# Earlier sums in chunk 0, reordered pairs, and the lower halves of the second blocks on GpSimd

## The diff under test

The program, with its arithmetic, stays; order, places and one engine change.

- In chunk 0 the load of piece 16 is issued before that of piece 15, and the modality and bias loads after pieces 18 and 19. GpSimd no longer waits for piece 12 to clear the list before the last four weight sums; it clears it after them. It adds the rows of chunk 1 after the last sum. ACT makes the upper part of a sum ahead of the cosine of its block. The first four sums are made one block later.
- The sum of the pair that comes first (m = 4) is written into its ring place directly by ACT and DVE, and is stored from there.
- In the pairs DVE does its third quarter addition earlier, and the lower parts of the next chunk's rows later; ACT copies the fourth part ahead of `make_whole`. The logits quota is the same in every chunk.
- In chunks 1 to 4 GpSimd makes `g_lo` of each second block `b`, which DVE made before.

```diff
         SUMMED = (5, 7, 9, 11, 16, 17, 18, 19)
-        SUM_AT = {2: 0, 4: 1, 6: 2, 8: 3, 10: 4, 11: 5, 12: 6, 13: 7}
-        QUOTA = [(2 if c > 1 else 0, 2, 5, 5, 5, 5, 5, 3) if c < NCH - 2 else (2 if c == NCH - 2 else 0, 2, 6, 6, 6, 6, 6, 0)
-                 for c in range(1, NCH)]
-        LOGITS_BY = list(itertools.accumulate(q for row in QUOTA for q in row))
+        SUM_AT = {3: 0, 5: 1, 7: 2, 9: 3, 10: 4, 11: 5, 12: 6, 13: 7}
+        QUOTA = (0, 2, 6, 6, 6, 6, 6, 0)
+        LOGITS_BY = list(itertools.accumulate(QUOTA * (NCH - 1)))
...
             return j + 4 if j < 4 else j - 4
+        def ring(w, s):
+            return w[:, 0:EP * PIECE].rearrange("p (j q n) -> p j q n", q=4, n=HALF)[:, 4 * s:4 * s + 4, 2, :]
+        def by_quarter(x):
+            return x.rearrange("p (q n) -> p q n", n=HALF)
+        def sums_place(m):
+            if m == 4:
+                return ring(w_hi, 0), ring(w_lo, 0)
+            return by_quarter(sum_hi[m % 2][:, :]), by_quarter(sum_lo[:, :] if m < 4 else raw_r[:, SUMMED[m] % 4, :])
...
                 j, s = N % NP, N % 2
-                if N < 2:
-                    sp.wait_ge(hidden_done, FB1 // 2 * (N + 1))
+                if N == 1:
+                    sp.wait_ge(hidden_done, FB1)
                 else:
                     sp.wait_ge(product_done, PRODUCTS * (N - 2) + 5)
+                if N == 2:
+                    wait_sums_stored(sp, sums_of(0))
                 if N < NP:
...
                 for i, w in enumerate((w_hi, w_lo)):
-                    to = w[:, 0:EP * PIECE].rearrange("p (j q n) -> p j q n", q=4, n=HALF)[:, 4 * s:4 * s + 4, 2, :]
-                    sp.dma_start(to.bitcast(F32), sums_dram[j, i].rearrange("p (q n) -> p q n", n=HALF)).then_inc(ring_loaded[s], 16)
+                    sp.dma_start(ring(w, s).bitcast(F32), by_quarter(sums_dram[j, i])).then_inc(ring_loaded[s], 16)
...
             stage1_over(sp)
-            for j in range(8, PIECES):
+            for j in (8, 9, 10, 11, 12, 13, 14, 16, 15, 17):
                 load_dense(j)
             load_chunk(1)
+            for j in (18, 19):
+                load_dense(j)
             sp.dma_start(wg_sb[:, :, :], w_gate).then_inc(const_loaded, 16)
...
             sp.dma_start(bias_sb[:, :, :].rearrange("p m e -> p (m e)"), modality_bias.partition_broadcast(P)).then_inc(const_loaded, 16)
-            for j in range(PIECES, PIECES + 4):
-                load_dense(j)
-            load_sums(0)
             load_sums(1)
...
                 j = raw_piece(n)
-                pool.dma_start(sums_dram[j, 0], sum_hi[m % 2][:, :].bitcast(F32)).then_inc(sum_stored[m % 2], 16)
-                pool.dma_start(sums_dram[j, 1], sum_lo[:, :].bitcast(F32) if m < 4 else raw_r[:, n % 4, :].bitcast(F32)).then_inc(sum_stored[m % 2], 16)
+                for i, x in enumerate(sums_place(m)):
+                    pool.dma_start(by_quarter(sums_dram[j, i]), x.bitcast(F32)).then_inc(sum_stored[m % 2], 16)
...
                 store_weights(m)
-            pool.wait_ge(dw_lo_made, 12)
+            add_weights(4)
+            add_weights(5)
+            store_weights(4)
+            add_weights(6)
+            store_weights(5)
+            add_weights(7)
+            store_weights(6)
+            add_rows(1)
+            store_weights(7)
             pool.memset(empty_list, 8192.0).then_inc(list_emptied, 1)
...
                 pool.dma_start(list_dram[:, :].rearrange("(h p n) w -> h p (n w)", h=2, p=P)[half], empty_list).then_inc(list_filled, 16)
-            for m in range(4, 8):
-                add_weights(m)
-                if m == 5:
-                    add_rows(1)
-                store_weights(m)
             add_last_rows(1)
-            for c in range(2, NCH):
-                add_rows(c)
-                add_last_rows(c)
+            def lower_g(n):
+                pool.wait_ge(g_hi_made, n + 1)
+                pool.wait_ge(g_lo_made, n)
+                pool.tensor_tensor(g_lo[n % 3][:, :], h_of(n), g_hi[n % 3][:, :].bitcast(F32), ALU.subtract).then_inc(g_lo_made, 1)
+            for m in range(1, PAIRED - NP):
+                c, p = m // NP + 1, m % NP
+                lower_g(FB1 + 2 * m - 1)
+                if p == 4:
+                    add_rows(c + 1)
+                if p == NP - 1:
+                    add_last_rows(c + 1)
...
                     wait_sums_stored(act, m - 2)
-                act.activation(sum_hi[m % 2][:, :], raw[:, SUMMED[m] % 4, :], ACT.Copy).then_inc(sum_hi_made, 1)
+                act.activation(sums_place(m)[0], by_quarter(raw[:, SUMMED[m] % 4, :]), ACT.Copy).then_inc(sum_hi_made, 1)
...
                     act.wait_ge(product_done, PRODUCTS * (NP * (c - 1) - 1) + i + 1)
+                elif i == 0:
+                    act.wait_ge(sum_lo_made, 5)
                 elif i < 3:
...
                 for f in range(FB1):
+                    if f == FB1 - 1:
+                        upper_x(1, 1)
+                        upper_x(1, 2)
                     make_turns(f)
...
                         act.activation(sine[:, :], cfg_lo[:, 0:1], ACT.Sin, scale=0.0)
-                    if f >= FB1 - 3:
-                        upper_x(1, f - FB1 + 3)
+                    if f in SUM_AT:
+                        upper_sums(SUM_AT[f])
+                    if f == FB1 - 2:
+                        upper_x(1, 0)
                     if f == FB1 - 1:
...
                         split_dense(f + 4)
-                    if f in SUM_AT:
-                        upper_sums(SUM_AT[f])
...
                 make_turns(FB1 + 2 * N)
+                copy_part(N, 3)
                 make_whole(FB1 + 2 * N)
-                copy_part(N, 3)
...
                     wait_sums_stored(dve, m - 1)
-                of = raw[:, SUMMED[m] % 4, :]
-                dve.tensor_tensor(sum_lo[:, :] if m < 4 else raw_r[:, SUMMED[m] % 4, :], of, sum_hi[m % 2][:, :].bitcast(F32), ALU.subtract).then_inc(sum_lo_made, 1)
+                hi, lo = sums_place(m)
+                dve.tensor_tensor(lo, by_quarter(raw[:, SUMMED[m] % 4, :]), hi.bitcast(F32), ALU.subtract).then_inc(sum_lo_made, 1)
...
                 dve.wait_ge(g_hi_made, n + 1)
+                at_least(dve, g_lo_made, n)
                 dve.tensor_tensor(g_lo[n % 3][:, :], h_of(n) if n >= FB1 else g_sb[:, :], g_hi[n % 3][:, :].bitcast(F32), ALU.subtract).then_inc(g_lo_made, 1)
...
                 for f in range(FB1):
+                    if f == FB1 - 1:
+                        lower_x(1, 1)
+                        lower_x(1, 2)
                     make_frac(f)
                     if f == FB1 - 1:
-                        lower_x(1, 2)
                         lower_x(1, 3)
...
                     make_g(f)
-                    if f >= FB1 - 3:
-                        lower_x(1, f - FB1 + 3)
+                    if f == FB1 - 2:
+                        lower_x(1, 0)
                     lower_g(f)
...
                 ahead = p == NP - 1 and c + 1 < NCH
-                quota = QUOTA[c - 1][p]
+                quota = QUOTA[p]
                 last = c == NCH - 1
...
                     copy_y(c - 1, 3)
+                if N == 0:
+                    lower_x(c, 6)
+                if b and N >= PAIRED - NP:
+                    lower_g(b)
+                add_part(N, 2)
+                if last and p == NP - 1:
+                    split_rows(0, FIRST_TURN)
                 if ahead:
                     lower_x(c + 1, 2)
-                if N == 0:
-                    lower_x(c, 6)
-                if last and p == NP - 1:
-                    split_rows(0, FIRST_TURN)
-                if b:
-                    lower_g(b)
+                some_logits(quota - (0 if p == 1 else (quota + 1) // 3 + quota // 3))
                 if ahead:
                     lower_x(c + 1, 3)
-                add_part(N, 2)
-                some_logits(quota - (0 if p == 1 else (quota + 1) // 3 + quota // 3))
+                make_frac(FB1 + 2 * N)
                 if ahead:
                     lower_x(c + 1, 4)
-                make_frac(FB1 + 2 * N)
                 if c == NCH - 2 and p == NP - 2:
...
                 c, p = N // NP + 1, N % NP
-                own, ring = p * PIECE, [(4 * (p % 2) + q) * PIECE + 2 * HALF for q in range(4)]
-                at, to, fresh = ((own, XP_BANK, True), (ring[3], Z_BANK, True), (ring[0], XP_BANK, False), (ring[1], Z_BANK, False),
-                                 (ring[2], XP_BANK, False), (own + HALF, own_bank(N), True), (own + 3 * HALF, XP_BANK, False))[i]
+                own, sums = p * PIECE, [(4 * (p % 2) + q) * PIECE + 2 * HALF for q in range(4)]
+                at, to, fresh = ((own, XP_BANK, True), (sums[3], Z_BANK, True), (sums[0], XP_BANK, False), (sums[1], Z_BANK, False),
+                                 (sums[2], XP_BANK, False), (own + HALF, own_bank(N), True), (own + 3 * HALF, XP_BANK, False))[i]
                 if p == 0:
...
                 if i == 1:
```

(5 more changed lines are left out.)

## The computation

```python
def reference(q, k, v, n_sink, window, moe, moe2):
    a = attention(q, k, v, n_sink, window)      # softmax over 4 sinks and a window of 128
    x = a.transpose(0, 2, 1, 3).reshape(3072, 512)
    h = x @ w_in                                # 512 -> 2048
    y = (h * np.cos(h)) @ w_out                 # 2048 -> 512
    logits = y @ w_gate + modality_bias[modality_id]
    e = np.argmax(logits, axis=1)               # one of 8 experts
    return gate_w * (np.maximum(y @ w1[e], 0) @ w2[e])
```

## Baseline

| | |
|---|---|
| median of 3 runs | 1090.77 us (1089.83 to 1091.71) |
| profiled execution: its own time, its span | 1090.25 us, 1088.3 us |
| PE busy | 1033.8 us, 95% |
| DVE busy | 723.7 us, 67% |
| ACT busy | 578.3 us, 53% |
| POOL busy | 352.3 us, 32% |
| mean of one logits operation (L1627, DVE, x160) | 731 ns |
| chain that ended last | PE 68%, DVE 10%, ACT 7%, issue 6%, POOL 4% |

### Its profile

The page is one execution under the profiler, slowest core; times in us unless marked ns, Lnnn a source line. Parts: engine busy times, 40 slices in busy tenths (PEclk is TensorE's granted clock), DMA queues, the critical chain, the costliest instruction groups (busy, mean ns, idle before and its releaser), DMA issues.

```text
span 1088.3 us, 20790 instructions
## 1 busy us (share of the span) xinstructions
PE 1033.8 (95%) x6574; PEld 917.9 (84%) x6575; DVE 723.7 (67%) x1570; ACT 578.3 (53%) x1238; POOL 352.3 (32%) x442
## 2 busy tenths in 40 slices
PE   7999999999489999999999999999899999999997
PEld 7999999877378888888898888788789998899996
DVE  7899999776468887887877887886853222622223
ACT  6888888654255665666566557556633222422112
POOL 6888888442621001000100100240342222322222
PEclk9999999999789999999999999999999999999999
DMA  6777788356644426344424543443354111311100
GB/s 201 203 215 203 223 247 264 128 154 232 195 174 170 150 98 213 107 145 166 155 98 146 173 133 111 138 137 118 120 204 126 39 40 42 115 49 52 53 19 21
DMA packets 108106, 151.69 MB, mean 139 GB/s; under 512 B 13694, under 2 KB 83710, under 8 KB 108032
## 3 DMA queue, kind: packets, MB, share of 16 engines
q1 hardware_dynamic: 99248, 127.61, 36.9%
q0 software_dynamic: 8512, 22.79, 5.9%
q10 hardware_dynamic: 272, 0.39, 0.1%
HBM read 123.29 MB, written 30.08 MB: 141 GB/s over the span
## 4 chain that ended last, share of the span: by engine, by line
PE 68%; DVE 10%; ACT 7%; issue 6%; POOL 4%; SPq 1%; DMA 1%; ACTq 0%; POOLq 0%; DVEq 0%
PE twin L2293 13%; PE twin L2356 12%; PE twin L2371 11%; PE twin L2249 7%; PE bank L2249 6%; PE bank L2123 6%; PE bank L2102 2%; PE twin L2090 2%; PE twin L2089 2%; PE bank L2130 2%; ACT g_hi L1181 1%; DVE h_sb L1673 1%; DVE g_sb L1627 1%; PE bank L2317 1%; PE bank L2293 1%
## 5 line engine op out<-in xcount | busy, mean ns | idle before, releaser
L2356 PE MATMUL twin<-xg_both,w_hi 128*128 128x256 f32 x768 | 140.2, 282 | 1.9 <-issue 0.9
L1949 DVE SCALAR_TENSOR_TENSOR g_lo<-twin,g_hi 128x256 fp32r<-128x256 f32 x96 | 40.7, 424 | 144.6 <-ACT g_hi L1286 144.4
L2356 PEld LDWEIGHTS twin<-xg_both,w_hi 128*128 128x128 f32 x768 | 121.9, 188 | 8.7 <-issue 2.3
L1286 ACT ACTIVATE g_hi<-twin 128x256 fp32r<-128x256 f32 x96 | 36.8, 384 | 160.5 <-PE twin L2356 160.3
L1627 DVE CUSTOM_DVE_ANT_0 g_sb<-y_sb,raw 128x512 f32<-128x512 f32 x160 | 117.0, 731 | 7.0 <-DMA raw<-w_gate_rows 2.7
L2293 PEld LDWEIGHTS twin<-raw_r,w_hi 128*128 128x128 f32 x480 | 81.5, 192 | 32.3 <-ACT h_sb L1191 10.7
L2293 PE MATMUL twin<-raw_r,w_hi 128*128 128x256 f32 x480 | 93.9, 288 | 14.2 <-ACT h_sb L1191 9.2
L2356 PE MATMUL twin<-xg_both,w_lo 128*128 128x256 f32 x384 | 107.2, 279 | 0.0
L2293 PEld LDWEIGHTS twin<-x_zone,w_hi 128*128 128x128 f32 x512 | 86.3, 188 | 19.2 <-DVE h_sb L1673 7.6
L2293 PE MATMUL twin<-x_zone,w_hi 128*128 128x256 f32 x512 | 97.7, 284 | 4.7 <-DVE h_sb L1673 4.0
L1176 ACT ACTIVATE turns<-turns 128x512 f32<-128x512 f32 x96 | 60.4, 630 | 61.3 <-DVE turns L1653 31.5
(11 more groups left out here) (290 smaller groups left out, 2864.7 us busy)
## 6 DMA issues: line engine op xcount, KB each, us to landing
w_hi<-sums_scratch SPq DMA_DIRECT2D x40, 512.0 KB, 3.9
w_lo<-sums_scratch SPq DMA_DIRECT2D x40, 512.0 KB, 5.3
raw<-w_expert SPq DMA_DIRECT2D x24, 512.0 KB, 4.5
raw_q<-q_twice SPq DMA_DIRECT2D x31, 384.0 KB, 3.8
raw<-w_dense SPq DMA_DIRECT2D x20, 512.0 KB, 5.9
raw<-w_gate_rows SPq DMA_DIRECT2D x40, 256.0 KB, 4.9
raw_k<-k_twice SPq DMA_DIRECT2D x16, 448.0 KB, 3.9
raw_k<-k_twice SPq DMA_DIRECT2D x16, 416.0 KB, 4.8
```

The lines of the kernel that those rows point to most:

```text
L1286: act.activation(h_hi[f % 4], EH_BANK[f % 2][:, 0:TT], ACT.Relu).then_inc(h_hi_made, 1)
L1949: dve.scalar_tensor_tensor(out=h_lo[f % 4], in0=EH_BANK[f % 2][:, 0:TT], scalar=0.0, in1=h_hi[f % 4].bitcast(F32), op0=ALU.max, op1=ALU.su ...
L2356: last = pe.matmul(EH_BANK[f % 2][:, 0:TT], a[:, w], b[:, k, :, :], start=x == 0, stop=x == 3 * KD - 1)
```

## On the chip

The edit saved 1.5% of the run time.

| | median us | lowest to highest | ratio to before, 95% interval |
|---|---|---|---|
| before | 1090.62 | 1089.83 to 1091.71 | |
| the changed kernel | 1074.03 | 1073.57 to 1074.65 | 0.9848 (0.983 to 0.9865) |

The change took off 16.6 us. The profiled execution has a span of 1072.0 us, 16.3 us less than before.

A forecast was written before the change was run, and what follows sets the result against it. TensorE was taken to set the time in the pairs but to wait at the end of chunk 0; 13 + 2 + 6 - 3 = 18 us off 1090.8 us gave 1073 us, range 1063 to 1084 us.

The forecast's parts named there:

- chunk 0 15 us: End of chunk 0: 13 us of TensorE's waits gone and 2 us from the clock, the 15 us of chunk 0.
- the pairs 3 us net: In the pairs: 6 us from the earlier copy and addition, less some 3 us given back by slowed additions.
- The load of piece 16 comes out from behind the bias load: End of chunk 0: GpSimd stood idle 14.10 us for piece 16; issuing it before piece 15, bias load moved, frees the sum.
- the first sum must no longer go out to memory and back: Start of the pairs: the first sum's way out and back is dropped, needed only because the pairs now start earlier.
- Of 20.6 us about 13 go: End of chunk 0: of TensorE's waits, 15.9 us for g_sb and 4.7 us ahead of the first products, about 13 go.
- With the long wait gone the clock should not fall: First products after chunk 0: 12 us at clock 0.76 cost 2.9 us, of which 2 us were counted as gain.
- The earlier copy and addition in the pairs: In the pairs: PE's waits, 9.8 us for ScalarE's copies and 4.0 us for VectorE's additions, fall by perhaps half, 6 us.
- GpSimd costs VectorE as much as it takes over: In the pairs: each of 32 GpSimd operations costs VectorE about 0.7 to 0.9 us, as much as the lower part handed over.
- The slowed additions "give back some 3 us": In the pairs: VectorE's additions, slowed beside GpSimd's operations, may give back some 3 us of the gain.
- My strongest way to slower: In the pairs: slowed VectorE operations release PE's banks; 32 x 0.9 = 29 us against chunk 0's 15 us; slower had chance 0.06.

## Review

### Why the prediction was nearly right, and where it was not

The main cause of the 16.6 us is the order of the load queue at the end of chunk 0, and after it the new order (with its logits quota) inside the pairs. Moving the lower parts to GpSimd, the part that names the change, gives next to nothing on top of them. With the load order changed alone the kernel took 1081.45 us, 1.1% or 10.3 us under its own kernel before; with the whole of the reordered chunk 0 alone 1081.73 us; with the new order of the pairs added to that 1075.55 us; with GpSimd's part added to that 1074.03 us, at the same ratio to before (0.9848 against 0.9847).

I forecast 1073 us, and the measured time is 1074.03 us. Part of that agreement is luck: two errors of opposite sign cancel in part. I gave chunk 0 15 us and it gave 9.4 us by the traces; I gave the pairs 3 us net and they gave 6.4 us.

1. **The load of piece 16 comes out from behind the bias load: right.** GpSimd had waited 14.10 us for it, and the bias load had held the queue ahead of it for 11.52 us. In the changed kernel the fifth sum begins at 266.60 instead of 277.47 us, and the wait of 12.1 us is gone. With the load order changed alone chunk 0 is 10.2 us shorter, so the rest of its reordering, taken together, adds nothing to that. I also held that the first sum must no longer go out to memory and back because the pairs start earlier. With the load order changed alone it still went that way, the pairs started at 301.38 us against 301.00 us, and PE did not wait for it.

2. **"Of 20.6 us about 13 go", PE's waits at the end of chunk 0: mis-sized.** The waits of PE there fell from 20.6 to 6.3 + 5.4 + 0.9 = 12.6 us, so 8.0 us went. Two things were missed. The wait ahead of the first products hangs on block 14's own chain through VectorE and stays, at 5.4 us after 4.7 us. And with the first four sums one block later GpSimd, which works in order, stood for 7.84 us behind the store of the fourth, so that ACT and VectorE met the fifth sum unready and PE lost 4.5 us. With those four sums put back to their old blocks the kernel took 1072.06 us; PE's longest wait among the blocks fell to 2.7 us and chunk 0 was 2.5 us shorter in the trace, though the 95% intervals of the two ratios to before overlap.

3. **"With the long wait gone the clock should not fall", counted at 2 us: wrong in its reason, and about 1 us in size.** In the changed kernel the granted clock of TensorE was 0.66 from 270 to 280 us, after the 4.5 us wait, and 0.84 in the first 12 us of the products, where it had been 0.76: 12 x (0.84 - 0.76) = 1.0 us. With the first four sums put back the longest wait among the blocks was 2.7 us, and the clock stayed at 1.00 from 270 to 290 us. But with the load order alone it was 0.83 from 270 to 280 us after a wait of only 1.8 us, so the length of one wait does not decide it.

4. **The earlier copy and addition in the pairs, 6 us from half of PE's waits for them: right in size, only half of it in those waits.** With the pairs' order changed and VectorE still making all lower parts, the four measured chunk intervals took 348.8 us against 355.2 us in the old order: 6.4 us. The waits for ScalarE's copies fell from 10.1 to 5.2 us, but those for VectorE's additions, which I also counted, rose from 3.8 to 5.7 us. That is 3.0 us; most of the rest lies in PE's busy time, 3.1 us less for the same matmuls at the same clock, for which the traces give no cause. By the program, ACT's copy no longer stands behind `make_whole`, and the third addition comes ahead of logits and row splits; which of the two does it was not tried. The logits quota was changed with them, and its part is not known.

5. **GpSimd costs VectorE as much as it takes over: right.** I put the cost at 0.7 to 0.9 us for each operation, and counted 32 of them; there are 31. VectorE's busy time was 726.8 us with GpSimd's part and 726.7 us without. With GpSimd working twice it was 755.9 us, 0.94 us for each of the 31 added operations, and the kernel took 1093.67 us. The Trainium skill, in "GPSIMD Engine Reference", section "Specifications", says that GpSimd's SBUF interfaces are shared with VectorE, with contention for VectorE instructions that have two SBUF inputs or run in a two-port mode. The trace agrees: the logits operation with two SBUF inputs went from a mean of 733 to 871 ns between 340 and 650 us, with single ones at 1.59 us, while the third quarter addition, with one input in PSUM, had 413 and 419 ns, although it ran beside each of GpSimd's operations.

6. **The slowed additions "give back some 3 us" of the gain: wrong.** The additions were not slowed (413 and 419 ns), and nothing was given back: the pairs took 348.4 us with GpSimd's part and 348.8 us without it. The lengthened operations are mostly logits, and PE is nowhere listed as waiting for these. The same part in the old order of the pairs even gained 3.6 us, and VectorE's busy time fell by 7.9 us. My strongest way to slower, at 1105 us, had the slowed VectorE operations hold up PE. That cost showed only when GpSimd's work was doubled, which spares VectorE nothing more: 19.6 us for 31 more GpSimd operations, 0.63 us each.

What stays open: the shares of the copy, the addition and the quota within the 6.4 us, the shares of the two moves in the load queue within the 10.2 us, why the bias load held its queue for 11.52 us before and for 2.90 to 5.27 us when issued later, and whether GpSimd operations placed away from the logits would gain in the new order too. None of these was tried.

### What to carry to other kernels

Before handing an elementwise operation from VectorE to GpSimd, ask what VectorE will be doing at that moment: with logits, which have two SBUF inputs, beside 21.3 us of GpSimd's work, VectorE's busy time did not fall at all for 31 operations handed over; with logits beside 13.2 us and more idle time beside the rest it fell by 7.9 us. A small load that is issued ahead of a large one can hold the large one up far longer than its size says; look at how long each issue stayed in the queue, and at what the first engine behind it waits for. And where a total comes out as forecast, split it at fixed points of the trace: here chunk 0 fell 5.6 us short and the pairs gave 3.4 us more than forecast.

### What the runs showed of the hardware that was not expected

- The SyncE queue spent 11.52 us on a bias load of 8 KB when it was issued in the middle of the piece loads (DMA share 0.97 from 260 to 270 us), and 2.90 to 5.27 us in the seven kernels that issued it behind them. Why is not shown.
- With GpSimd working twice, the second operation, right behind the first, took 1.62 us in the mean and the first 1.30 us, though VectorE's lengthened operations ran beside both. What lengthens the second was not tried.
- After a PE wait of 4.5 us at block 10 the granted clock was 0.66 from 270 to 280 us, and after waits of 1.1 and 2.7 us at blocks 10 and 11 it stayed at 1.00. After a wait of 1.8 us at block 10, with the load order changed alone, it was 0.83. So a shorter wait was followed by a lower clock than a longer one, and what decides it was not found.
